# A gated scan, a routed MLP and a gated MLP: the gated MLP's rows in expert order, its first group prepared inside the last expert

## The chip, the cores and the metric

The kernel runs on one core of one Trainium2 chip. The metric is the device time in microseconds (us) of one launch; the profile adds one execution taken by the hardware profiler, whose trace gives start and length of each instruction on each engine: TensorE (PE, with its weight loads as PEld), VectorE (DVE), ScalarE (ACT), GpSimd (POOL) and SyncE (SP), which here only issues DMAs.

## The reference

Three stages in a row. A gated scan over 768 steps for 2 batches of 8 heads of width 48 gives 1536 token rows of 384. A routed MLP sends each row to one of 8 experts, and a gated MLP with an RMS norm works on the result:

```python
logits = x @ w_gate                       # [1536, 8]
expert_idx = np.argmax(logits, axis=1)    # first 384 (capacity) tokens of an expert are kept
h = np.maximum(np.einsum('ecd,edf->ecf', disp, w1), 0.0)   # d 384, f 1024
y = np.einsum('ecf,efd->ecd', h, w2)
out[i] = gate_w[i] * y[expert_idx[i], pos[i]]              # kept rows only, others 0
...
rms = np.sqrt(np.mean(x * x, axis=-1, keepdims=True) + 1e-06)
xn = x / rms * rms_g
g = xn @ w_gate                           # 384 x 1536
silu = g * (1.0 / (1.0 + np.exp(-g)))
return (silu * (xn @ w_val) @ w_out)      # 1536 x 384
```

Each row of the gated MLP depends on its own token only, so the rows can be worked on in any order if each is written to its own place.

## The kernel before

Precision: every large product is made of three TensorE matmuls on operands split into a high and a low part. ScalarE writes the high part (a copy), VectorE the low part (the difference); a staged weight buffer (S1, S2, S3) is free for its next load when both have read it.

**Scan and routing (to about 261 us).** The scan stores its rows to `x_scratch` in DRAM. VectorE then finds each token's expert and its position in it (`pos`), and TensorE turns this into the list of source rows per expert, `src_i`. At the end VectorE sets `more` to 1 if any expert has more than 256 tokens; the code for that case (the overflow branch, "more") is skipped with the data of the run.

**Experts (loop `expert(i, n)`, written for each engine; 8 experts, E = 8).** POOL gathers an expert's 256 rows in two indirect DMAs (L459) into LAND, two experts ahead. For one expert TensorE does 8 column tiles of the first product (9 matmuls of 256 columns each, L1423), then turns the next expert's rows (6 transposes, L1432, `turn_land`), then the second product (L1454) in two halves j = 0 and 1 of 24 matmuls of 384 columns, into banks 4 and 5. A first-product tile f waits from f = 4 on for VectorE's low part of tile f - 4. ScalarE splits W2 and the ReLU output in turns (L684, L686), then the next expert's x (L671) and W1 (L665), then one 384-column piece of the gated MLP's gate or value weights (L691, staged in S3); VectorE follows with the low parts (L1133, L1136, L1119, L1112, L1143). At the end VectorE copies each half (L1148) and ScalarE's queue stores it to `y_scratch` (L695). SP issues the weight loads in order, each behind the wait that frees its buffer: W1, W2 and the gate/value piece of the next expert.

**Between expert 6 and expert 7** VectorE computes, in eight short operations (L1155 to L1164), the place of each token in `y_scratch` (`slot_i`) and its gate weight (`gk`).

**Hand-over to the gated MLP.** After expert 7 each engine tests `more` and jumps over the overflow branch. SP loads the output weights (SO, L399) once W1 and W2 of expert 7 are split; ScalarE and VectorE split them into WO (L720, L1221). POOL waits for all y stores and gathers the token rows in token order, 16 chunks of 96 rows (L486). ScalarE sums the squares of a chunk (L729), takes the root (L734, which needs another function table, preloaded by the read of `unread`, L723), VectorE finishes the factor (L1186 to L1193) and scales the chunks (L1196), TensorE turns them (L1500, `turn_xn`), ScalarE and VectorE write the split XNT (L740, L1202).

**Gated MLP.** 4 groups g of 384 tokens. A group is 12 column tiles f of 18 matmuls of 384 columns (L1423; gate product in banks 2 and 3, value product in 4 and 5), each followed by SiLU on ScalarE (L759, yet another table), the product HF on VectorE (L1232) and its split HT (L745, L1208); then 3 output tiles of 36 matmuls (L1532), each copied by VectorE (L1214) and stored by SP (L403). TensorE starts tile f when HF of tile f - 2 is written. The next group's chunks are squared under f = 0 to 3, its root is taken at f = 5 (`TG2 + 1`), and its turn stands before tile f = 9 (`XN_AT`), its split right behind; the output products of a group wait for that split. The order of all this is written out by hand in each engine's program; nothing is planned at run time.

## Time and profile before

| what | value |
|---|---|
| median of 3 runs | 669.47 us (669.44 to 669.71) |
| profiled execution, span from first to last instruction | 668.0 us |
| its own time | the page gives the span alone |
| PE busy, share of the span | 529.0 us, 79% |
| DVE / ACT / POOL busy | 404.2 / 265.4 / 42.0 us |
| mean granted TensorE clock | 0.941 of full speed |
| DMA traffic | 67.87 MB, mean 102 GB/s |
| PE's share of the chain that ended last | 73% |

The span counts from the first to the last instruction. The busy shares are means over three stages that differ, so the stage around the edit has to be read from the chain of waits and the timeline. The chain is followed back from the last instruction: each piece is either work or the time of a wait. A bracket behind a timeline row is the engine's idle time ahead of it and what ended it. A granted clock of 1.00 is TensorE's 2.4 GHz, 0.50 is 1.2 GHz.

### The profile page before, as it was taken

The page shows a single profiled execution, that of the slowest core. Times are in us where ns is not written, and L with a number is a line of the kernel's source. Part 1 is how long each engine was busy: PE and PEld are TensorE (multiplying, and loading weights), DVE is VectorE, ACT ScalarE, POOL GpSimd, SP SyncE. Part 2 cuts the span into 40 slices and gives each one's busy share as a digit, 9 for nine tenths or more (in the row PEclk, how much of TensorE's full clock was granted, in tenths as well). Part 3 has the DMA queues.
Part 4 walks back from the last instruction along what each step waited for, and adds up shares of the span by engine and source line. Part 5 has one row for each costly group of instructions (what it writes and reads, how often), then busy time and mean ns, then how long its engine had stood idle before and what let it go on. Part 6 is the DMA issues. An engine that isn't in the chain of part 4 may idle for free.

```text
span 668.0 us, 9699 instructions
## 1 busy us (share of the span) xinstructions
PE 529.0 (79%) x3777; PEld 520.5 (78%) x3777; DVE 404.2 (61%) x686; ACT 265.4 (40%) x515; POOL 42.0 (6%) x59
## 2 busy tenths in 40 slices
PE   0049305059999992799999999199999999999998
PEld 0049304058999991699999998199999999999998
DVE  5799999996857657488878885524314402431331
ACT  2842127197211112466666663644215303511220
POOL 2000000000000003211111000620000000000000
PEclk9999997669999995699999999689999999999999
DMA  8990000116533213476777665310000000000000
GB/s 330 309 164 1 0 0 1 71 77 237 177 78 85 63 38 97 150 249 248 248 243 255 228 228 179 101 54 0 13 25 1 1 24 13 1 13 24 1 1 35
DMA packets 54395, 67.87 MB, mean 102 GB/s; under 512 B 25424, under 2 KB 44368, under 8 KB 53840
## 3 DMA queue, kind: packets, MB, share of 16 engines
q1 hardware_dynamic: 49456, 58.62, 28.2%
q0 software_dynamic: 1792, 5.51, 2.7%
q10 hardware_dynamic: 3104, 3.16, 1.3%
q8 instruction: 28, 0.46, 0.3%
q14 instruction: 15, 0.12, 0.1%
HBM read 53.12 MB, written 14.16 MB: 101 GB/s over the span
## 4 chain that ended last, share of the span: by engine, by line
PE 73%; DVE 4%; issue 3%; DMA 1%; ACT 1%; DVEq 0%; POOL 0%; POOLq 0%; ACTq 0%
PE bank L1423 33%; PE bank L1532 11%; PE bank L1454 10%; PE bank L1321 3%; PE bank L1382 3%; PE bank L1355 3%; PE bank L1384 3%; PE bank L1254 3%; PE bank L1367 1%; PE bank L1432 1%; DMA arena<-x_scratch,src_i 1%; DVE arena L871 1%; PE bank L1500 1%; PE bank L1409 0%; DVE arena L796 0%
## 5 line engine op out<-in xcount | busy, mean ns | idle before, releaser
L1423 PE MATMUL bank<-XNT,WG 128*128 128x384 f32 x432 | 84.5, 339 | 3.2 <-DVE XNT L1202 2.2
L1232 DVE TENSOR_TENSOR HF<-arena,bank 128x384 f32<-128x384 f32 x48 | 26.6, 554 | 99.0 <-PE bank L1423 97.5
L1423 PE MATMUL bank<-XNT,WV 128*128 128x384 f32 x432 | 83.1, 336 | 0.0
L1423 PEld LDWEIGHTS bank<-XNT,WG 128*128 128x128 f32 x432 | 76.6, 191 | 3.8 <-issue 2.5
L759 ACT ACTIVATE arena<-bank 128x384 f32<-128x384 f32 x48 | 23.6, 492 | 135.8 <-PE bank L1423 135.2
L1423 PEld LDWEIGHTS bank<-XNT,WV 128*128 128x128 f32 x432 | 76.3, 189 | 0.0
L1532 PE MATMUL bank<-WO,HT 128*128 128x384 f32 x432 | 75.5, 334 | 0.0
L1254 PE MATMUL bank<-ident,arena 128*96 128x128 f32 x192 | 29.5, 327 | 57.6 <-DVE arena L860 57.6
L1532 PEld LDWEIGHTS bank<-WO,HT 128*128 128x128 f32 x432 | 74.9, 188 | 0.0
L1254 PEld LDWEIGHTS bank<-ident,arena 128*96 128x96 f32 x192 | 26.2, 153 | 60.7 <-DVE arena L860 31.8
L1423 PE MATMUL bank<-XDT,W 128*128 128x256 f32 x576 | 72.1, 287 | 1.3 <-DVE XDT L1119 1.3
L1423 PEld LDWEIGHTS bank<-XDT,W 128*128 128x128 f32 x576 | 71.7, 196 | 1.7 <-issue 1.7
L1454 PE MATMUL bank<-W,HT 128*128 128x384 f32 x384 | 68.5, 336 | 0.0
L1454 PEld LDWEIGHTS bank<-W,HT 128*128 128x128 f32 x384 | 66.3, 188 | 0.0
L1276 PE MATMUL bank<-ident,arena 96*104 96x96 f32 x64 | 13.5, 371 | 42.1 <-DMA arena<-in_moe_w_gate_dram 42.1
L684 ACT ACTIVATE W<-S 128x384 fp32r<-128x384 f32 x64 | 33.2, 518 | 32.6 <-DVE arena L1148 32.6
L1214 DVE COPY arena<-bank 128x384 f32<-128x384 f32 x12 | 6.7, 558 | 63.4 <-PE bank L1532 63.4
L1276 PEld LDWEIGHTS bank<-ident,arena 96*104 96x104 f32 x64 | 11.1, 226 | 42.1 <-issue 42.1
L1133 DVE TENSOR_TENSOR W<-S,W 128x384 fp32r<-128x384 f32 x64 | 35.5, 555 | 7.5 <-ACT W L684 7.5
L1382 PE MATMUL bank<-arena 96*96 96x56 f32 x256 | 39.9, 247 | 0.0
L1384 PE MATMUL bank<-arena 96*96 96x56 f32 x224 | 37.3, 248 | 0.0
L459 POOL DMA_INDIRECT arena<-x_scratch,src_i x16 | 20.8, 1301 | 180.6 <-DVE src_i L1097 104.1
(167 smaller groups left out, 837.9 us busy)
## 6 DMA issues: line engine op xcount, KB each, us to landing
S<-in_moe_w_dram SPq DMA_DIRECT2D x32, 768.0 KB, 6.3
kh_scratch<-arena SPq DMA_DIRECT2D x4, 1152.0 KB, 4.2
arena<-kh_scratch SPq DMA_DIRECT2D x6, 576.0 KB, 4.8
y_scratch<-arena ACTq DMA_DIRECT2D x16, 192.0 KB, 5.6
arena<-in_a_re_dram SPq DMA_DIRECT2D x4, 576.0 KB, 7.4
arena<-in_a_im_dram SPq DMA_DIRECT2D x4, 576.0 KB, 8.5
arena<-in_q_dram SPq DMA_DIRECT2D x4, 576.0 KB, 13.4
arena<-in_k_dram SPq DMA_DIRECT2D x4, 576.0 KB, 16.9
```

The source lines that it names most:

```text
L459: pool.indirect_dma_start(out=LAND[:, e % 2, j, :], out_offset=None, in_=x_dram, in_offset=bass.IndirectOffsetOnAxis(ap=src_i[:, j, e:e + ...
L684: act.activation(W2[:, 0, f, :], S2[:, f, :], ACT.Copy).then_inc(s["w2_high"], 1)
L759: act.activation(SG[:, f % 2, :], bank[2 + f % 2][:, 0:TB], ACT.Silu)\
L1133: dve.tensor_tensor(W2[:, 1, f, :], S2[:, f, :], W2[:, 0, f, :].bitcast(fp32), ALU.subtract).then_inc(s["w2_ready"], 1)
L1232: dve.tensor_tensor(HF[:, f % 2, :], SG[:, f % 2, :], bank[4 + f % 2][:, 0:TB], ALU.mult)\
L1254: last = pe.transpose(bank[slot % 6][0:R, j * P:(j + 1) * P], src_b[:, g * TG + j].rearrange("p r d -> p (r d)"), ident[:])
L1276: last = pe.transpose(bank[g % 2][0:D + DW, j * C:(j + 1) * C], flat_v[:, at:at + D + DW], ident[0:C, 0:C])
L1382: last = pe.matmul(y, PR[:, c % 2, n, :], VVc[:, n, c, :], start=True, stop=(c == 0))
L1384: last = pe.matmul(y, QTc[:, n, c, :], ST[:, c % 2, n, :], start=False, stop=True)
L1423: last = pe.matmul(to, l, r, start=(n == 0), stop=(n == len(steps) - 1))
L1454: done = pe.matmul(bank[4 + j][:, 0:DM], HT[:, a, f, j * P:(j + 1) * P], W2[:, b, f, :], start=(f == 0 and k == 0), stop=(f == FT - 1 and ...
L1532: last = pe.matmul(bank[6 + n % 2][:, 0:DM], HT2[:, a, f, t * P:(t + 1) * P], WO[:, b, f, :], start=(f == 0 and k == 0), stop=(f == FT2 - ...
```

## The change

The diff does this:

- The gated MLP takes its rows ranked by expert. VectorE computes each token's rank (13 short operations behind expert 1; the eight operations of slot and gate weight move from before expert 7 to behind expert 0). A record of 12 bytes per token (slot, token number, gate weight) is scattered to the token's rank in `order_scratch` by 16 indirect DMAs of POOL, between the gathers for experts 4 and 5, and SP reloads the list as [128, 12, 3] behind its loads for expert 5.
- Rows are now gathered in 12 tiles of 128 rows. The first group needs rows of the first experts alone, so its gather waits for experts 0 to 4's y stores and for the last W1 split, whose buffer it lands in.
- In expert 7, ScalarE and VectorE do the squares, the root and the scaling of group 0 ahead of the last y copies; TensorE turns group 0 between the two halves of the second product; the split of XNT stands before the copy and store of the second half. The MLP's first two tiles wait for the copies that free banks 4 and 5.
- The squares have one scratch instead of two; a group's squares are at f = 5 to 7, the root at f = 8, the turn before f = 10.
- WO's split moves from the hand-over into tiles 1 to 4 of group 0. The preload of the root's table is gone.
- The overflow branch moves on all five engines from behind the experts to ahead of them; SP waits for `more` before its first gate piece.
- Output rows are scattered by POOL's indirect DMA to their tokens' places; SP issued plain stores before.
- The buffers are placed anew to make room.

```diff
-    XN_AT = 9
+    NT = NTOK // P
+    XN_AT = 10
     XN_BANK = (0, 1, 6)
-    NYG = 12
+    NYG = 2 * TO
...
+    order_dram = nc.dram_tensor("order_scratch", [NTOK, 3], i32).ap()
...
-        SO = placed("SO", 26112, FT2, DM, dt=fp32)
-        WO = placed("WO", 0, 2, FT2, DM)
-        XNT = [placed(f"XNT{n}", at, 2, KM, TB) for n, at in enumerate((9216, 26112))]
+        SO = placed("SO", 27264, FT2, DM, dt=fp32)
+        WO = placed("WO", 2304, 2, FT2, DM)
+        XNT = [placed(f"XNT{n}", at, 2, KM, TB) for n, at in enumerate((0, 21504))]
...
+        more_xt, more_h = region(39168, KM, P), region(39552, FT, P)
+
+        YG = [region(at, DM) for at in (26112, 26496, 26880, 23808, 24192, 51072)]
+        SG = region(24576, 2, TB)
+        OS = region(11520, 2, DM)
+        SQ = region(50688, DM)
 
         ident = sb("ident", [P, P])
...
             sp.wait_ge(s["onehot_ready"], 1)
+            sp.wait_ge(s["more_ready"], 1)
+            some = sp.value_load(more[0:1, 0:1], min_val=0, max_val=1)
+            with sp.If(some > 0):
+                for e in range(E):
+                    if e >= 1:
+                        sp.wait_ge(s["more_ydone"], e)
...
+                sp.wait_ge(s["more_ydone"], E)
...
+                if e == 5:
+                    sp.wait_ge(s["order_stored"], 16 * NX)
+                    sp.dma_start(order[:], order_p).then_inc(s["order_loaded"], 16)
+
             sp.wait_ge(s["w1_ready"], FT * E)
             sp.wait_ge(s["w2_ready"], FT * E)
             sp.dma_start(SO, moe2_w_out.rearrange("(t p) m -> p t m", p=P)).then_inc(s["wo_loaded"], 16)
...
             for n in range(2):
-                sp.wait_ge(out_stored[n], 16 + 16 * NTOK // P // 2)
+                sp.wait_ge(out_stored[n], 16 * NT // 2)
 
...
+            def fetch_y(g, rows=E * CAP):
+                for t in range(g * TO, (g + 1) * TO):
+                    pool.indirect_dma_start(
+                        out=YG[t % NYG], out_offset=None, in_=y_dram[0:rows],
+                        in_offset=bass.IndirectOffsetOnAxis(ap=order[:, t, 0:1], axis=0),
+                        bounds_check=rows - 1, oob_is_err=False).then_inc(yg_landed[t % NYG], 16)
+
...
+            fetch_x(0)
+            fetch_x(1)
+
             pool.wait_ge(s["more_ready"], 1)
             some = pool.value_load(more[0:1, 0:1], min_val=0, max_val=1)
...
+            for e in range(2, 5):
+                fetch_x(e)
+            pool.wait_ge(s["entry_ready"], 2)
+            pool.wait_ge(s["rank_ready"], 1)
+            for t in range(NX):
+                pool.indirect_dma_start(
+                    out=order_dram, out_offset=bass.IndirectOffsetOnAxis(ap=rank_i[:, t:t + 1], axis=0),
+                    in_=entry[:, t, :], in_offset=None,
+                    bounds_check=NTOK - 1, oob_is_err=False).then_inc(s["order_stored"], 16)
+            for e in range(5, E):
+                fetch_x(e)
+
+
+            pool.wait_ge(s["order_loaded"], 16)
+            pool.wait_ge(s["y_cleared"], 16)
+            pool.wait_ge(s["w1_ready"], FT * E)
+            pool.wait_ge(y_stored[0], 16 * MB * 4)
+            pool.wait_ge(y_stored[1], 16 * MB * 3)
+            fetch_y(0, 5 * CAP)
             for n in range(2):
                 pool.wait_ge(y_stored[n], MB * (16 + 16 * E // 2))
-            for t in range(NX):
-                if t >= NYG:
-                    pool.wait_ge(s["xn_turned"], KM * ((t - NYG) // TG2 + 1))
+            fetch_y(1)
+            for g in range(2, NTB):
+                pool.wait_ge(s["xn_turned"], KM * (g - 1))
+                fetch_y(g)
+            for t in range(NT):
+                pool.wait_ge(s["o_evac"], t + 1)
                 pool.indirect_dma_start(
-                    out=YG[:, t % NYG, :], out_offset=None, in_=y_dram,
-                    in_offset=bass.IndirectOffsetOnAxis(ap=slot_i[:, t:t + 1], axis=0),
-                    bounds_check=E * CAP - 1, oob_is_err=False).then_inc(yg_landed[t % NYG], 16)
-
-        FIRST_CONSTS, NCONST = 18, 23
+                    out=out, out_offset=bass.IndirectOffsetOnAxis(ap=order[:, t, 1:2], axis=0),
+                    in_=OS[:, t % 2, :], in_offset=None,
...
             w1_high(0, 0)
+
+            act.wait_ge(s["more_ready"], 1)
+            some = act.value_load(more[0:1, 0:1], min_val=0, max_val=1)
+            with act.If(some > 0):
...
             xdt_high(0, 0)
...
+            def sum_squares(t):
+                act.wait_ge(yg_landed[t % NYG], 16 * (t // NYG + 1))
+                if t >= 1:
+                    act.wait_ge(s["yg_ssq"], t)
+                act.activation(SQ, YG[t % NYG], ACT.Square, scale=gk[:, t:t + 1],
+                               accum_out=ssq[:, t:t + 1]).then_inc(s["yg_ssq"], 1)
...
+                if last:
+                    act.wait_ge(s["w2_ready"], FT * E)
+                    for t in range(TO):
+                        sum_squares(t)
+                    root(0)
 
                 for j in range(MB):
+                    if last and j == 1:
+                        act.wait_ge(s["rg_loaded"], 16)
...
-            act.activation(unread[:], gk[:, 0:1], ACT.Sqrt)
...
+                    if g == 0 and 1 <= f <= 4:
+                        if f == 1:
+                            act.wait_ge(s["wo_loaded"], 16)
+                        wo_high(f - 1)
 
                     if g + 1 < NTB:
-                        if f < TG2:
-                            sum_squares((g + 1) * TG2 + f)
-                        if f == TG2 + 1:
+                        if XN_AT - 5 <= f < XN_AT - 2:
+                            sum_squares((g + 1) * TO + f - (XN_AT - 5))
+                        if f == XN_AT - 2:
                             root(g + 1)
                         if f == XN_AT:
...
+                if last:
+                    root(0)
                 dve.wait_ge(y_stored[n], i * (16 * MB) + 16 * MB)
                 for j in range(MB):
+                    if last and j == 1:
+                        xn_low(0)
                     dve.wait_ge(s["y2_done"], nth(i, n, MB, j + 1))
                     dve.tensor_copy(YS[:, n, j, :], bank[4 + j][:, 0:DM]).then_inc(s["y2_evac"], 1)
...
-            with dve.Fori(0, E // 2 - 1) as i:
-                expert(i, 0)
-                expert(i, 1)
-            expert(E // 2 - 1, 0)
+            expert(0, 0)
...
-            dve.tensor_scalar(slot_i[:], slot, float(E * CAP), None, ALU.add).then_inc(s["slot_ready"], 1)
+            dve.wait_ge(s["consts_ready"], NCONST)
+            dve.scalar_tensor_tensor(out=entry[:, :, 0], in0=slot, scalar=float(E * CAP), in1=keep,
+                                     op0=ALU.add, op1=ALU.mult).then_inc(s["entry_ready"], 1)
...
-            dve.tensor_tensor(gk[:], gate, keep, ALU.mult).then_inc(s["gk_ready"], 1)
+            dve.tensor_tensor(entry[:, :, 2].bitcast(fp32), gate, keep, ALU.mult).then_inc(s["entry_ready"], 1)
+            expert(0, 1)
+
+
+            totals = run[:, :, NX - 1:NX].rearrange("p e t -> p (e t)")
+            link(dve.tensor_scalar(split[:, 1], totals, float(CAP), None, ALU.min))
+            link(dve.tensor_tensor(split[:, 0], totals, split[:, 1], ALU.subtract))
+            flat = "p w e -> p (w e)"
+            link(dve.tensor_tensor_scan(ahead.rearrange(flat), unit[:], split.rearrange(flat), 0.0,
+                                        ALU.mult, ALU.add))
+            link(dve.tensor_tensor(ahead, ahead, split, ALU.subtract))
+            for w, at in ((0, lost_at), (1, kept_at)):
+                link(dve.tensor_tensor(within, onehot, ahead[:, w:w + 1].broadcast_to([C, NX, E]), ALU.mult))
+                link(dve.tensor_reduce(at, within, AX, ALU.add))
+            link(dve.tensor_scalar(lost_at, lost_at, -float(CAP), None, ALU.add))
+            link(dve.tensor_tensor(kept_at, kept_at, lost_at, ALU.subtract))
+            link(dve.tensor_tensor(kept_at, kept_at, keep, ALU.mult))
+            link(dve.tensor_tensor(lost_at, lost_at, pos, ALU.add))
+            dve.tensor_tensor(rank_i[:], lost_at, kept_at, ALU.add).then_inc(s["rank_ready"], 1)
+
+            with dve.Fori(1, E // 2 - 1) as i:
+                expert(i, 0)
+                expert(i, 1)
+            expert(E // 2 - 1, 0)
...
-            turn_xn(0)
-            pe.wait_ge(s["wgv_ready"], E)
...
+                for j in range(MB):
+                    if last and j == 1:
+                        turn_xn(0)
...
+                    if g == 0 and f % (FT2 * 2 // E) == 0:
+                        pe.wait_ge(s["wgv_ready"], 2 * (f // (FT2 * 2 // E)) + 2)
+                    if n < 2:
+                        pe.wait_ge(s["y2_evac"], MB * E - 1 + n)
```

## Rows read from the trace of the kernel before

**Rows 1.** The page's first line.

```profile
span 668.0 us, 9699 instructions
```

**Rows 2.** Chain of waits in order of time, whole span: start, us, what.

```profile
273.70 10.62 PE bank L1423 x72
...
407.63 8.34 PE bank L1454 x48
...
433.92 8.69 PE bank L1423 x36
...
443.31 22.13 PE bank L1423 x126
...
494.56 28.08 PE bank L1423 x162
522.64 0.99 PE bank L1500 x12
...
665.15 0.56 DVE arena L1214
```

**Rows 3.** Timeline of expert 7: start, us, engine, line, operation.

```profile
391.84 3.83 DVE L1112 TENSOR_TENSOR W<-S,W 128x384 fp32r<-128x384 f32 x8
...
407.94 1.16 ACT L691 ACTIVATE WV<-S 128x1152 fp32r<-128x1152 f32 x1
...
409.13 1.36 DVE L1143 TENSOR_TENSOR WV<-S,WV 128x1152 fp32r<-128x1152 f32 x1 [0.63 <-ACT WV L691]
```

**Rows 4.** POOL's gathers of y, grouped by line: count | busy, mean ns | idle before.

```profile
L486 POOL DMA_INDIRECT arena<-y_scratch,slot_i x16 | 15.9, 992 | 65.3 <-DMA y_scratch<-arena 60.7 <-issue 4.6
```

**Rows 5.** POOL's gathers of x up to 290 us: instruction ns, and landing.

```profile
L459 POOL DMA_INDIRECT arena<-x_scratch,src_i x8: 997/998/4290, 261.7 to 286.7; - x8
...
DMA to landing us min/median/max: 2.9/4.4/8.7
```

**Rows 6.** Timeline of the hand-over to the MLP.

```profile
424.01 0.61 ACT L729 ACTIVATE arena<-arena,gk 96x384 f32<-96x384 f32 x1 [0.40 <-DMA arena<-y_scratch,slot_i]
424.53 0.19 ACT L729 ACTIVATION_READ_ACCUMULATOR arena<-arena,gk 96x1 f32 x1
...
428.06 0.17 DVE L1189 RECIPROCAL rr<-rms 96x4 f32<-96x4 f32 x1 [0.27 <-issue]
...
429.06 1.43 DVE L1196 TENSOR_SCALAR arena<-arena,fac 96x384 f32<-96x384 f32 x4
...
431.49 1.52 ACT L740 ACTIVATE XNT<-bank,rms_g 128x384 fp32r<-128x384 f32 x3 [3.46 <-PE bank L1500]
```

**Rows 7.** Timeline of the MLP's first tiles.

```profile
439.78 1.28 ACT L759 ACT_TABLE_LOAD   x1 [6.77 <-remote]
...
441.07 0.49 ACT L759 ACTIVATE arena<-bank 128x384 f32<-128x384 f32 x1
...
442.70 0.55 DVE L1232 TENSOR_TENSOR HF<-arena,bank 128x384 f32<-128x384 f32 x1 [8.93 <-PE bank L1423]
```

**Rows 8.** Timeline of the MLP's group 1.

```profile
515.74 1.41 DVE L1196 TENSOR_SCALAR arena<-arena,fac 96x384 f32<-96x384 f32 x4
...
527.82 1.66 DVE L1202 SCALAR_TENSOR_TENSOR XNT<-bank,rms_g,XNT 128x384 fp32r<-128x384 f32 x3
```

**Rows 9.** Timeline of VectorE behind the safe branch.

```profile
252.03 0.28 DVE L1057 TENSOR_REDUCE arena<-arena 96x16 f32<-96x128 f32 x1 [1.37 <-issue]
```

**Rows 10.** Stretches: busy (x) of PE, PEld, DVE, ACT, POOL, granted clock, DMA share, GB/s.

```profile
249.90:250.50 0.60, 0.00 (x0) 0.00 (x0) 0.07 (x1) 0.49 (x1) 0.00 (x0) 0.87 0.00 0
265.00:270.00 5.00, 0.00 (x0) 0.00 (x0) 0.00 (x0) 0.00 (x0) 4.01 (x4) 0.50 1.03 341
420.00:421.00 1.00, 0.00 (x0) 0.00 (x0) 1.00 (x2) 1.00 (x2) 1.00 (x1) 1.00 0.00 0
```

**Rows 11.** DMA issues: count, KB each, median us to landing.

```profile
arena<-in_v_dram SPq DMA_DIRECT2D x1, 2304.0 KB, 30.3
...
out_dram<-arena SPq DMA_DIRECT2D x12, 192.0 KB, 1.9
```

More of the change, by code:

```diff
@@ L242, in gated_scan_moe_glu_kernel @@
         lmax, choice, denom, gate, pos, late, place, keep, slot = (routed(NX) for _ in range(9))
+        kept_at, lost_at, rank = (routed(NX) for _ in range(3))
+        split, ahead = routed(2, E), routed(2, E)
         onehot_b = routed(NX, E, dt=bf16)
@@ L1222, in _ @@
                    .then_inc(s["wo_ready"], 1)
-            root(0)
-            xn_low(0)
             for g in range(NTB):
@@ L1434, in turn_land, with turn_xn @@
                     last.then_inc(s["land_turned"], 1)
+            def turn_xn(g):
+                if g >= 1:
+                    pe.wait_ge(s["o_evac"], (g - 1) * TO)
+                for t in range(TO):
+                    pe.wait_ge(s["xn_ready"], g * TO + t + 1)
+                    for m in range(KM):
+                        last = pe.transpose(bank[XN_BANK[m]][:, t * P:(t + 1) * P],
+                                            YG[(g * TO + t) % NYG][:, m * P:(m + 1) * P], ident[:])
+                        if t == TO - 1:
+                            last.then_inc(s["xn_turned"], 1)
             def expert(i, n, last=False):
```

253 lines of the change are left out of this document (107 added, 146 removed).

## The prediction

> **What bounds the kernel now.** I read the page's share table (TensorE busy four fifths of the span), then the chain of waits in order of time, then the timeline of the place that the diff edits, then the granted clock there. The profiled span is 668.0 us [rows 1]; the page gives no other time for that execution, so I set the span against the median of 669.47 us and carry the difference of 1.5 us unchanged. A change in the span is taken as the same change in the time, and 0.2% (1.3 us) is about what a measurement can tell from no change.
>
> The chain [rows 2] shows TensorE as the bound wherever it has data: expert 0 starts at 273.70, the second product of expert 7 runs 407.63 to 415.97, and the gated MLP needs 28.08 us for 9 column tiles, 3.12 each, without idle time. Between them is one hole. TensorE stops at 415.97, starts the MLP at 433.92 at half clock, and reaches its third tile (f = 2) only at 443.31; from there it is steady. The change aims at this hole. Its serial contents are the last y store, POOL's gathers, the squares, the root, the transposes and the split. The reader should take 443.31 as the mark: the forecast is the move of that instant, plus what changes behind it.
>
> **The last expert, instant by instant.** Up to the end of expert 7's first product nothing in the hole's new place differs; ScalarE copies the last gate/value piece 407.94 to 409.10, and VectorE splits it until 410.49 [rows 3]. The gather of group 0 is issued when the last W1 is split, at 391.84 + 3.83 = 395.7. It needs three POOL issues, the last 2 x 1.3 behind the first (0.99 busy and 4.6/15 idle each [rows 4]), and each lands 2.9 to 8.7 us after its issue [rows 5]: 407.0 at the worst. ScalarE reaches the squares at 409.10, so the gather costs nothing; its cover is 2 us at the worst landing, nearly 8 at the best.
>
> Squares: 0.61 each, the accumulator read ending 0.71 after the start [rows 6]. The scratch is now single, each waits for the read before it, so 0.80 apart: the third ends at 409.10 + 1.60 + 0.71 = 411.4. The root needs the other function table, 1.28 us, and then starts at once [rows 7]: 412.7, ending at 412.9. The VectorE chain from reciprocal to first scaling is 429.06 - 428.06 = 1.00 [rows 6], so scaling starts at 413.9; four 96-row chunks took 1.43, so three 128-row tiles of the same width take 1.07: ready at 414.3, 414.6, 415.0.
>
> TensorE comes to these transposes after half of the second product, at 407.63 + 8.34/2 = 411.8, or 411.6 by the issue of its matmuls, which runs 0.2 ahead of their ends. It idles from 411.6 to 414.3, **a new pause of 2.7 us**, then follows the tiles to 415.4. The second half runs to 419.6. Under it lie VectorE's late copy (415.0 to 415.6), ScalarE's store issue (to 416.2), the high parts (1.52 [rows 6]) and the low parts (1.66 [rows 8], starting one high part behind): done at 418.4, 1.2 us before TensorE wants them. The MLP's bank 5 is free when the last copy ends, 420.2, and is wanted at 422.7.
>
> So the MLP starts at 419.6, warm, and f = 2 starts 6.24 later, at 425.85. Against 443.31 that is -17.46. Before, the 7 tiles after the mark took 22.13 where 7 x 3.12 is 21.84 [rows 2]: another -0.3, as that start was still ragged. **Term 1: -17.8.**
>
> On the table load, row and page differ. The row has 1.28 us with an ACTIVATE 0.01 behind [rows 7]. The Trainium skill (ScalarE: Activation LUTs, What ACT_TABLE_LOAD costs) states a further drain, 2.66 us in all; by it the pause would be 1.4 longer and the sum 654.6. I take the row.
>
> **Ahead of the experts.** The overflow branch moves from behind the experts to here, on five engines, and SP now waits for it before it fetches the first gate piece, which before went out while the routing was computed and now goes at 262 to 263. One such skip left VectorE idle 1.37 us [rows 9]. The bound below is nothing: TensorE waits for x rows until past 270, while the split of expert 0's W1 (3.8 us, now from 262.6) ends at 266.4. The bound above comes from data: 0.59 MB now shares the DMA engines with the first W1 fetch and the x gathers, in a stretch already full at 341 GB/s [rows 10], 1.7 us of their time. The engines serve the queues side by side, so the gathers see little of it. **Term 2: +0.3**, bounds 0 and 1.7.
>
> **Between experts.** Eight small routing operations move from before expert 7 to behind expert 0, and 13 new ones (rank) stand behind expert 1: four of 96x128 at 0.3 [rows 9] and nine short ones at 0.2 (five such fill the 1.00 of the root's chain [rows 6]), 3.0 us on VectorE. TensorE's fifth column tile waits only for the first low part. Eight such took 1.6 us before expert 7, and its products ran on without a gap; 1.4 more just reaches that tile. **Term 3: +0.1**, bounds 0 and 1.5 (their whole excess).
>
> POOL then issues 16 scatters of 96 short records, near 1.26 each, 20 us, from 315 to 335, with the gather for expert 5 behind them. Expert 5's rows are wanted at about 355 (an expert takes (415.97 - 273.70 - 2.1)/8 = 17.5, and its rows are turned in the middle of the one before), so 335 + 1.3 + 4.4 leaves 14 us. SP's queue waits for them only after its fetches for expert 5, near 362; then the reload of the list, 1,536 short runs, goes in front of expert 6's weights. The v load, 12,288 runs, landed in 30.3 us [rows 11], so an eighth is 3.8. ScalarE wants W1 of expert 6 near 373, 11 us after 362, and TensorE's first product of expert 6 comes at 381: room for the list in front. Zero; cover about 4 us.
>
> **In the MLP.** WO's split moves under g = 0, f = 1 to 4, a quarter of the size of rows 3's pieces in each: ScalarE then has 1.16 and two operations of 0.5, VectorE 1.36 and two of 0.56, both under 3.12. The next group's squares, root and scaling start three tiles later. In group 1, f = 5 starts at 494.56 + 5 x 3.12 = 510.2 and the scaling at 515.74 [rows 8], 5.6 later; now it begins 5.6 after f = 8, while f = 10 comes at 6.24, and three tiles at 0.36 keep up with the transposes. The low parts ended at 529.48 [rows 8], where the output product starts at 522.64 + 0.99 + 9.36 = 532.99 by the chain; one column tile later they end 0.4 before it. **Term 4: 0**, bounds 0 and +1 (three groups of 0.3).
>
> **The end.** The 12 output stores go from SP to POOL as scatters. Eleven are hidden (6.24 us a tile, two buffers). The last is not: the copy ends at 665.71 and the span 2.3 later, with a landing of 1.9 [rows 2, 11]. An indirect DMA lands at least 2.9 after its issue [rows 5], so 1.0 more, and 0.1 for POOL's wake. **Term 5: +1.1**, bounds +0.5 and +2.6 (the median landing of 4.4, under load).
>
> **Sum:** -17.8 + 0.3 + 0.1 + 0 + 1.1 = -16.3; 669.47 - 16.3 = **653.2 us**, span 651.7.
>
> **The rivals.**
> - *The late first SiLU comes again.* Before, the first g product was done nine half-clock matmuls after 433.92, near 437.1, but the table load began at 439.78, and HF at 442.70, over 1 us after the SiLU; TensorE then idled 1.0 before f = 2 [rows 7]. The trace names no releaser. If 2.6 + 1.1 come again, HF is at 427.3 against 425.85: +1.4, **654.6**. Against it: the start is warm and no gathers run. Chance 0.20.
> - *The clock falls in the pause.* After dense 384-column products the grant stayed at 1.00 for 5 us of idle, until about 421; after the scan's short matmuls it fell within 0.6 us of the last [rows 10]. Here dense products precede, and 2.7 us is less than 5. If it falls, the price is that of the MLP's cold start before: 433.92 to 443.31 is 9.39, less 1.0 of idle and 6.24 of warm work, +2.1, **655.3**. Chance 0.08.
> - *The skips and the fetch behind them delay expert 0* by the upper bound: +1.4 over the sum, **654.6**. Chance 0.12. The Trainium skill (Runtime: NRT & Kernel Launch, Instruction fetch mechanics) speaks for it: a taken branch out of the loaded instructions must fetch its target first. The 1.37 us row agrees in kind.
> - *The table load costs its drain too:* a pause 1.4 longer, **654.6**. Chance 0.05, as the row contradicts it.
> - *Output scatters land like loaded gathers,* 4.4: **654.7**. Chance 0.06.
> - *The change doesn't do what it says:* group 0's rows are not in by 409.1, so that the wait stands inside expert 7. Each microsecond late costs one; even at 5 us late it is **658.2**. Chance 0.02.
> - *Slower: the record scatters are slow.* POOL's first gather took 4.29 us [rows 5]. If all 16 scatters did, with 0.3 between, they would end at 315 + 73 = 388; expert 5's rows would come at about 393 instead of 355, +38 on an idle TensorE: **691**. It decides from 2.9 us a scatter (315 + 51 + 5.7 = 355 + 16.3). Against it: all the other gathers took 1.0. Chance 0.04.
>
> **How the numbers follow.** The forecast has 0.43; the seven cases above 0.57. Low end: terms 2 and 3 at nothing, the tail at +0.5, the start as smooth as it can be: 651.8. High end: the cases of 654.6 to 655.3 and one more upper bound beside them (tail 1.5, fetch 1.4): 658.0. Left out are the two last cases and the stacking of three. Faster by over 0.2%: 0.94; within: 0.01; slower: 0.05.
>
> **What would show it.** In the changed profile: TensorE idle 2.5 to 3 us between the two halves of expert 7's second product, and none before the MLP; clock 1.00 through it; f = 2 about 17.5 us earlier than before, less what expert 0's start shifts; POOL's 16 scatters at 1 to 1.3 us, ending before 340; expert 0 starting within 0.5 us of 273.7; the end 3.3 us after the last copy. Wrong would be any idle time of TensorE beyond those, above all at f = 2, in expert 5, or before an output product.

## The result, and the profile after

The changed kernel takes **654.69 us** (median of 4 runs, 653.63 to 656.69), the kernel before 669.46 us beside it (669.21 to 669.71): ratio 0.9782 [0.9767, 0.9797]. The profiled execution took 654.24 us, its span is 652.5. The forecast was 653.2 in a range of 651.8 to 658.0: the sign and the size hold, and three of the five terms behind them do not.

The page's first line and its row of engines (busy us, share of the span, instructions):

```profile
span 652.5 us, 9679 instructions
...
PE 525.4 (81%) x3765; PEld 516.7 (79%) x3765; DVE 404.5 (62%) x695; ACT 262.6 (40%) x506; POOL 64.1 (10%) x85
```

The chain of waits of the changed kernel, in order of time (start, us, what), with the marks of [rows 2] as far as they exist again:

```profile
271.05 10.16 PE bank L1509 x72
...
312.51 4.55 PE bank L1509 x36
...
396.49 8.64 PE bank L1509 x72
...
405.44 1.16 ACT WV L754
...
408.81 1.28 ACT L734
...
411.83 1.21 PE bank L1528 x9
413.04 4.17 PE bank L1553 x24
417.21 31.20 PE bank L1509 x180
448.42 1.10 PE bank L1528 x9
...
645.27 0.57 DVE arena L1275
...
645.89 0.51 issue
646.40 1.21 POOLq L103
```

The hole between the last expert and the MLP is gone from the chain: where [rows 2] had 415.97 to 433.92 without a product, the chain leaves TensorE once, for ScalarE and VectorE between 405.13 and 411.83, while TensorE itself works until 409.29. The timeline of the same kernel shows that place, the start and the end (start, us, engine, line, operation):

```profile
261.63 1.20 POOL L461 DMA_INDIRECT arena<-x_scratch,src_i  x1 [103.95 <-DVE src_i L1133]
261.97 3.84 DVE L1161 TENSOR_TENSOR W<-S,W 128x384 fp32r<-128x384 f32 x8 [0.90 <-DVE more L1141]
262.14 0.40 SPq L385 DMA_DIRECT2D S<-in_moe_w_gate_dram  x1
...
312.51 4.55 PE L1509 MATMUL bank<-XDT,W 128*128 128x256 f32 x36 [0.37 <-DVE HT L1208]
...
404.96 4.33 PE L1553 MATMUL bank<-W,HT 128*128 128x384 f32 x24
...
410.11 0.20 ACT L734 ACTIVATE arena<-arena 128x3 f32<-128x3 f32 x1
...
411.83 1.21 PE L1528 MATMUL bank<-ident,arena 128*128 128x128 f32 x9 [2.54 <-DVE arena L1192]
...
418.85 1.28 ACT L791 ACT_TABLE_LOAD   x1 [3.96 <-PE bank L1509]
...
420.15 0.49 ACT L791 ACTIVATE arena<-bank 128x384 f32<-128x384 f32 x1
...
423.29 1.03 PE L1509 MATMUL bank<-XNT,WG 128*128 128x384 f32 x5
...
646.62 0.98 POOL L521 DMA_INDIRECT out_dram<-arena,order  x1 [5.26 <-DVE arena L1275]
```

The reader sees the new pause of TensorE ahead of the transposes (L1528), 2.54 us against 2.7 forecast, the root (L734) 0.02 behind its table load of 408.81, the SiLU (L791) 0.02 behind its own, and f = 2 at 423.29. At the start POOL's first gather takes 1.20 us where it took 4.29 [rows 5], and VectorE begins its split behind the branch, 0.34 later than the gather.

Cut at the same marks, the two spans compare so. The second product of expert 7 starts at 407.46 in the timeline of before (its piece in the chain [rows 2] 0.17 later). The marks "second product" and "f = 2" are starts in the timeline on both sides; where TensorE runs without a break, the chain puts the same start 0.16 later.

| stretch | before, us | after, us | move | forecast |
|---|---|---|---|---|
| up to expert 0 | 273.70 | 271.05 | -2.65 | +0.3 (term 2) |
| from there to expert 7's second product | 133.76 | 133.91 | +0.15 | +0.1 (term 3) |
| from there to f = 2 | 35.85 | 18.33 | -17.52 | -17.5 (term 1) |
| from there to the last copy | 221.84 | 221.98 | +0.14 | -0.3 and 0 (terms 1, 4) |
| from the last copy's start to the end | 2.85 | 7.23 | +4.38 | +1.1 (term 5) |
| sum | 668.0 | 652.5 | -15.5 | -16.3 |

POOL's record scatters, grouped by line, answer the rival that would have made the kernel slower: 16 at a mean of 1.07 us, the last at 333.1, not 4.29 each.

```profile
L499 POOL DMA_INDIRECT order_scratch<-entry,rank_i x16 | 17.1, 1069 | 14.4 <-DVE rank_i L1257 9.8 <-issue 4.6
```

So the questions for the runs were: what gave 2.65 us at the start, what took 4.4 at the end, what stalls expert 2, and why executions of one kernel differ by 3 us.

### The profile page after: what moved, and what is told of

Read it like the earlier page. It is cut to its first block, busy times and chain, and to the rows that moved or that the text cites. A ratio compares the mean times of both kernels' runs of the same rounds, so it can differ in the third digit from the quotient of the medians.

```text
span 652.5 us, 9679 instructions
## 1 busy us (share of the span) xinstructions
PE 525.4 (81%) x3765; PEld 516.7 (79%) x3765; DVE 404.5 (62%) x695; ACT 262.6 (40%) x506; POOL 64.1 (10%) x85
## 4 chain that ended last, share of the span: by engine, by line
PE 73%; DVE 5%; ACT 1%; issue 1%; DMA 1%; POOLq 0%; DVEq 0%; POOL 0%; ACTq 0%
PE bank L1509 33%; PE bank L1595 11%; PE bank L1553 10%; PE bank L1381 3%; PE bank L1442 3%; PE bank L1415 3%; PE bank L1444 3%; PE bank L1314 3%; DMA arena<-x_scratch,src_i 1%; PE bank L1427 1%; PE bank L1518 1%; DVE arena L907 1%; PE bank L1528 1%; PE bank L1469 0%; DVE arena L905 0%
## 5 line engine op out<-in xcount | busy, mean ns | idle before, releaser
L1509 PE MATMUL bank<-XNT,WG 128*128 128x384 f32 x432 | 82.9, 335 | 0.0
L791 ACT ACTIVATE arena<-bank 128x384 f32<-128x384 f32 x48 | 23.6, 492 | 134.6 <-PE bank L1509 134.6
L1205 DVE TENSOR_TENSOR W<-S,W 128x384 fp32r<-128x384 f32 x64 | 35.4, 553 | 6.1 <-ACT W L747 6.1
L1161 DVE TENSOR_TENSOR W<-S,W 128x384 fp32r<-128x384 f32 x64 | 30.8, 552 | 2.4 <-ACT W L700 1.5
```

The lines of the kernel that those rows point to most:

```text
L791: act.activation(SG[:, f % 2, :], bank[2 + f % 2][:, 0:TB], ACT.Silu)\
L1161: dve.tensor_tensor(W1[:, 1, :, fs], S1[:, :, fs], W1[:, 0, :, fs].bitcast(fp32), ALU.subtract).then_inc(s["w1_ready"], 1)
L1205: dve.tensor_tensor(W2[:, 1, f, :], S2[:, f, :], W2[:, 0, f, :].bitcast(fp32), ALU.subtract).then_inc(s["w2_ready"], 1)
L1509: last = pe.matmul(to, l, r, start=(n == 0), stop=(n == len(steps) - 1))
```

## Experiments

### The end: who stores the last tile

**e1_sp_last.** The last tile goes from SP, as a plain store to a scratch tensor, the other eleven stay scatters. It leaves out 128 rows of the output.

```
+            sp.wait_ge(s["o_evac"], NT)
+            sp.dma_start(last_dram, OS[:, (NT - 1) % 2, :]).then_inc(s["last_stored"], 16)
             ...
-            for t in range(NT):                       (POOL's scatters)
+            for t in range(NT - 1):
```

> The changed kernel with its last output tile stored by SP's plain DMA to a scratch tensor (the scatters of the other 11 tiles stay); left out: the last 128 rows of the output. In the changed kernel the span ends 6.7 us after the last copy, before it was 2.3. Theory A: what is long is the end of the last POOL scatter itself (its issue 1.0, its landing, and some 3.3 us behind the landing): then the end is 2.3 after the last copy again, the span near 648 and the time near 650.3. Rival B: having software DMAs in flight at all in the MLP's last stage costs at the end, whoever stores the last tile: the end stays over 5 us and the time near 654. Rival C: the end is long for another reason (order of the waits at the end of SP's program): no change.

**e2_sp_all.** All twelve tiles from SP, in rank order, and POOL's scatter loop gone; the output's rows are not put back in token order.

```
+            for t in range(0, NT):
+                sp.wait_ge(s["o_evac"], t + 1)
+                sp.dma_start(out_t[t], OS[:, t % 2, :]).then_inc(out_stored[t % 2], 16)
```

> The changed kernel with all 12 output tiles stored by SP's plain DMA at their place in rank order; left out: the reordering of the output rows. Theory A and rival B: the end is 2.3 us after the last copy, time near 650.3, the column tiles of the MLP unchanged. If e1 is slow and this fast, B holds. If the output scatters also slow the MLP itself, this one is faster than e1 by more than 0.3 us.

e1 took 651.31 us (650.34 to 652.26; ratio 0.973 [0.9713, 0.9747]), e2 651.47 (649.49 to 654.34; 0.9746 [0.971, 0.9782]). The timeline of e1's end:

```profile
647.57 0.56 DVE L1279 COPY arena<-bank 128x384 f32<-128x384 f32 x1 [5.69 <-PE bank L1599]
648.15 0.34 SPq L408 DMA_DIRECT2D last_scratch<-arena  x1
```

In both runs the span ends 2.4 us behind the last copy (e1: 648.13 to 650.5; e2: 646.53 to 648.9), against 6.7 (645.83 to 652.5) in the changed kernel. One scatter, the last, carries the whole 4.3; the eleven ahead cost nothing: from the MLP's first matmul to the end of the last copy all three kernels take 228.8 us.

**e8_tail_probe.** The changed kernel, and behind its last scatter one more SP store, which waits for that scatter.

```
+            sp.dma_start(last_dram, OS[:, 0, :]).then_inc(s["last_stored"], 16)
+            sp.wait_ge(s["last_stored"], 16)
```

> The changed kernel with one plain SP store to a scratch tensor behind SP's last waits for the output stores; its issue time shows when the last scatter's semaphore has come. The scatter's data move within 2.6 us of its issue, at 649.2, but the span ends at 652.5. Theory A1: the semaphore comes with the data and the rest is the end of POOL's software queue or program: SP issues the probe near 0.3 us behind the data, and the span still ends 6.7 us after the last copy. Theory A2: the semaphore itself is late by about 3 us: the probe is issued near 6.5 us after the last copy and the span ends 2 us later than that.

657.48 us, span 655.7 (one execution). The timeline of its end:

```profile
648.51 0.56 DVE L1278 COPY arena<-bank 128x384 f32<-128x384 f32 x1 [5.69 <-PE bank L1598]
649.87 0.98 POOL L524 DMA_INDIRECT out_dram<-arena,order  x1 [5.26 <-DVE arena L1278]
652.52 0.34 SPq L409 DMA_DIRECT2D last_scratch<-arena  x1
```

SP passes its wait 1.7 us after POOL's instruction has ended (650.85), so the scatter is done by then; the store behind it lands 1.9 later, at 654.4, and a program that ends on such a store would end at 654.8 (2.3 behind the issue, as before the change). The span ends at 655.7, which is 4.85 behind POOL's instruction, as in the changed kernel (647.60 to 652.5: 4.90). The added store cost nothing.

**e12_tail_plain.** The last tile from POOL, but as a plain transfer to a scratch tensor (leaves out 128 rows of the output).

```
-            for t in range(NT):
+            for t in range(NT - 1):
             ...
+            pool.wait_ge(s["o_evac"], NT)
+            pool.dma_start(last_dram, OS[:, (NT - 1) % 2, :]).then_inc(out_stored[(NT - 1) % 2], 16)
```

> The changed kernel with its last output tile issued by POOL as a plain transfer to a scratch tensor, in place of the scatter by record number (leaves out the last 128 rows of the output). The end of the changed kernel lies 4.9 us behind POOL's last scatter instruction, and so it does where an SP store was put behind it. If it is POOL's own queue that ends late whatever the kind of transfer, the span ends about 6 to 6.7 us after the last copy here too. If it is the scatter by index, it ends about 2.4 to 3.5 us after the last copy, as with SP's store.

652.99 us, span 651.3 (one execution). The timeline of its end, then the stretches behind it (busy of PE, PEld, DVE, ACT, POOL, granted clock, DMA share, GB/s):

```profile
644.90 0.56 DVE L1278 COPY arena<-bank 128x384 f32<-128x384 f32 x1 [5.69 <-PE bank L1598]
645.75 0.61 POOL L527 DMA_DIRECT2D last_scratch<-arena  x1 [4.76 <-DVE arena L1278]
```

```profile
647.00:648.00 1.00, 0.00 (x0) 0.00 (x0) 0.00 (x0) 0.00 (x0) 0.00 (x0) 1.00 0.41 151
648.00:649.00 1.00, 0.00 (x0) 0.00 (x0) 0.00 (x0) 0.00 (x0) 0.00 (x0) 1.00 0.00 0
```

The data has moved by 648, and the span goes on to 651.3: 5.8 behind the copy, 4.9 behind POOL's instruction. It is POOL's transfer, not the index. The 0.9 us that it saves against the scatter is a shorter instruction (0.61 for 0.98) that starts 0.5 sooner. What holds the program's end in the last 3 us isn't in the trace.

### The start: VectorE and POOL's first gather

**e3_w1_first.** VectorE splits the first W1 ahead of its overflow branch, as it did before the change.

```
-            [the overflow branch, 15 lines]
             ...
             w1_low(0, 0)
+            [the overflow branch, 15 lines]
             xdt_low(0, 0)
```

> The changed kernel with VectorE's split of expert 0's W1 ahead of its overflow branch, as before the change; all else as changed. POOL's first gather took 4.3 us before and 1.2 us after, and expert 0 starts 2.6 us earlier after. Theory F1: a POOL DMA whose issue begins while VectorE already runs the W1 split is held up by it; the branch leaves VectorE idle for 0.9 us at just that time. Then here the first gather takes about 4.3 us again, expert 0 starts near 273.7 and the time rises by 2.5 to near 657.2. Rival F2: the length has to do with POOL's own program (place of its code, first call): it stays 1.2 us and the time near 654.7.

**e4_before_pause.** The kernel before, with a wait and a register load of VectorE in front of its W1 split.

```
             dve.tensor_copy(more[:], load[0:1, 1:2]).then_inc(s["more_ready"], 1)
+            dve.wait_ge(s["more_ready"], 1)
+            dve.value_load(more[0:1, 0:1], min_val=0, max_val=1)
```

> The kernel before with one load of the overflow flag added on VectorE ahead of its split of expert 0's W1, so that VectorE idles 0.9 us there; the value isn't used. F1: POOL's first gather takes 1.2 us instead of 4.3, expert 0 starts 2.5 us earlier, the time is near 667.0. F2: the gather stays at 4.3 us and the time at 669.5, as the split has slack.

e3: 661.04 us (658.46 to 661.45; 0.9868 [0.9842, 0.9893]), expert 0 at 275.55. e4: 666.21 (665.05 to 666.27; 0.9952 [0.9934, 0.997]), expert 0 at 270.25 instead of 273.70. Timeline of the kernel before, of e3, then of e4:

```profile
261.11 3.82 DVE L1112 TENSOR_TENSOR W<-S,W 128x384 fp32r<-128x384 f32 x8
261.72 4.29 POOL L459 DMA_INDIRECT arena<-x_scratch,src_i  x1 [104.13 <-DVE src_i L1097]
```

```profile
260.88 3.82 DVE L1146 TENSOR_TENSOR W<-S,W 128x384 fp32r<-128x384 f32 x8
261.52 4.26 POOL L461 DMA_INDIRECT arena<-x_scratch,src_i  x1 [103.95 <-DVE src_i L1133]
```

```profile
261.64 1.21 POOL L459 DMA_INDIRECT arena<-x_scratch,src_i  x1 [104.22 <-DVE src_i L1097]
261.79 3.84 DVE L1114 TENSOR_TENSOR W<-S,W 128x384 fp32r<-128x384 f32 x8 [0.69 <-DVE more L1105]
```

Shown both ways, in e3 against the changed kernel and in e4 against the one before: where the split starts 0.6 ahead of the gather, the gather takes 4.26 to 4.29 and ends 1.1 behind the split; where it starts 0.15 to 0.34 behind it, the gather takes 1.2. Two instructions that change no result bring expert 0 of the kernel before 3.45 us forward and save it 3.2 us (2.0 to 4.4 by the interval). The Trainium skill (SBUF — State Buffer, SBUF: two separate sides) says that a VectorE instruction with two SBUF inputs and a POOL instruction that reads SBUF exclude each other from one pair of ports, and that the one that starts first holds it for the whole instruction. The first gather agrees in kind, not in length: it ends behind all eight split instructions of 0.55 us. The changed kernel's second and third, at 263.14 and 264.64 in the middle of the eight, took 1.20 and 1.10. There rule and trace part, and the trace decides: only the first is held up. That the running split holds up the first gather is shown; by what means is not.

e3 came out 3.8 above the 657.2 expected. Its span is 7.2 longer than the changed kernel's: 4.50 are expert 0's start, 1.15 more have come by expert 7's second product (410.61 for 404.96), 1.03 of them in expert 0's first product, and 1.5 are a fall of the granted clock in the last expert, told below.

The two also size what I had named as term 2. With the gather slow, the change's start (late gate fetch, skips) puts expert 0 1.85 us later (275.55 against 273.70), with it fast 0.8 (271.05 against 270.25). The skip itself is small: VectorE idles 0.90 us ahead of the split with it, and 0.69 in e4, with the wait and the load alone.

**e7_wgv_early.** The changed kernel, the MLP's first gate weights asked for before SP waits for its branch.

```
+            fetch_wgv(0)
             sp.wait_ge(s["more_ready"], 1)
             some = sp.value_load(more[0:1, 0:1], min_val=0, max_val=1)
             ...
-            fetch_wgv(0)
```

> The changed kernel with SP's first gate piece fetched before SP waits for the overflow flag, as before the change. With VectorE's idle time kept, expert 0 started at 271.05 in the changed kernel and at 270.25 in the run of the kernel before with that idle time added; with the split first and the fetch late it started at 275.55, against 273.70. Theory R: the late fetch shares the DMA engines with the x gathers and costs 0.8 to 1.8 us: here expert 0 starts near 270.2 and the time is near 653.9 or less. Rival S: the gathers' own spread makes the difference and the fetch costs nothing: no change.

655.7 us (653.46 to 656.53; 0.9806 [0.9784, 0.9828]): no gain in the total. The second gather of x, from issue to landing, in the chains of the changed kernel and of e7:

```profile
263.14 5.71 DMA arena<-x_scratch,src_i
```

```profile
262.91 4.84 DMA arena<-x_scratch,src_i
```

In the three profiles with the gate fetch early and the first gather fast (e4, e7, and e10 below) this landing takes 4.83 to 4.88 us and expert 0 starts at 269.94 to 270.25; in the nine with the fetch behind the branch it takes 5.30 to 6.33, and expert 0 starts at 270.56 to 271.62. So the late fetch does delay expert 0, by 0.3 to 1.7 us. What that is worth in the total stays open, as expert 0's first product blurs it: it ends at 280.14 in e7, at 281.21 in the changed kernel, but anywhere from 280.8 (e12) to 282.6 (e8) in kernels with the late fetch, and at 281.06 in e10 with the early one.

The granted clock is what makes that product long or short. Stretches of the kernel before (busy of PE, PEld, DVE, ACT, POOL, granted clock, DMA share, GB/s):

```profile
274.00:278.00 4.00, 4.00 (x21) 4.00 (x21) 1.05 (x3) 0.90 (x3) 0.49 (x1) 0.54 0.30 90
278.00:282.00 4.00, 4.00 (x36) 4.00 (x36) 3.38 (x8) 3.08 (x8) 0.00 (x0) 1.00 0.20 16
```

Expert 0 begins at a granted clock of 0.50 and goes on at 1.00. Estimated from the means of such stretches, the rise comes 4.0 us into the product before, 2.9 in the changed kernel (0.53 from 273 to 274, 1.00 behind it), 5.5 in e1 (0.50 from 270 to 276, 0.95 in the next microsecond). The later experts' first products, at 1.00 throughout, take 8.63; this one takes 10.62, 10.16 and 11.31.

### Expert 2 and the thirteen rank operations

**e9_rank_split.** The first six go between the two output copies of expert 1, the rest stay.

```
+                    if j == 1 and between:
+                        between()
             ...
-            expert(0, 1)
+            expert(0, 1, between=rank_first)
```

> The changed kernel with the thirteen rank operations split in two lots, the first six (up to the first sum) put between the two output copies of expert 1 and the rest where they were. Theory (the operations in one lot, 3.3 us, make VectorE 0.6 us late for the sixth W1 piece of expert 2): the wait of TensorE inside expert 2's first product goes (9.20 us from its first matmul to the next product falls to about 8.65) and the span is 0.5 shorter. Rival (the wait is the DMA queue's, the record scatters start there too): the same 9.2 us. Neither can be read from the total against a scatter of 1 to 3 us between executions, only from the trace.

654.87 us (653.06 to 656.46; 0.9791 [0.9765, 0.9816]), as the changed kernel. In the changed kernel expert 2's first product took 9.20 (307.86 to 317.06), with VectorE named behind the 0.37 of idle time above. The chain of waits of e9 has it in one piece:

```profile
308.06 8.63 PE bank L1517 x72
316.69 0.66 PE bank L1526 x6
```

VectorE's lot of rank operations was the cause, and 0.57 us its price.

### The pause inside the last expert

**e5_turn_late.** The transposes of group 0 stand before f = 4 of the second half, not before the half.

```
-                    if last and j == 1:
-                        turn_xn(0)
                     for f in range(FT):
+                        if last and j == 1 and f == 4:
+                            turn_xn(0)
```

> The changed kernel with TensorE's turn of group 0 not between the halves of expert 7's second product but after four of the eight row blocks of the second half, 2.1 us later in its program. In the changed kernel TensorE idled 2.5 us ahead of the turn; in two of four profiles so far the granted clock fell to half within that pause and the work behind it took 1.6 us longer. Theory P: TensorE now reaches the turn near the time that the scaled rows are ready, so the pause is under 0.8 us, the clock stays at 1.00, and the MLP starts when the split is done, 1.2 to 1.4 us earlier against the first product's end: time near 653.0, with a smaller spread. Rival Q: the pause doesn't matter, as the split only moves from behind the second half to ahead of the MLP: the MLP starts no earlier, time near 654.7.

**e6_sqrt_early.** A square root of one column ahead of the last expert brings the table load there.

```
+            act.activation(unread[:], tiny_bias[:], ACT.Sqrt)
             expert(E // 2 - 1, 1, last=True)
```

> The changed kernel with a dummy root ahead of expert 7 on ScalarE, so that the root's table is loaded before the squares. If the table load of 1.28 us lies on the path: TensorE's pause before the turn shrinks from 2.5 to 1.3 us, the MLP starts 1.3 us earlier and, if a shorter pause also keeps the clock up, the time is near 653.0 with a small spread. Rival: the load only changes place and some copy in between loads the other table back, or VectorE is the later of the two: no change, 654.7.

e5: 653.91 us (652.88 to 654.24; 0.9772 [0.9749, 0.9794]); from the second product's start to the MLP's first matmul it takes 10.75 us (405.82 to 416.57), where the changed kernel takes 12.09 (404.96 to 417.05). e6: 653.27 (653.16 to 653.9; 0.9768 [0.9747, 0.979]); 11.00 (404.94 to 415.94), the root without a table load between. The pause ahead of the transposes in e5, then in e6:

```profile
412.69 1.21 PE L1528 MATMUL bank<-ident,arena 128*128 128x128 f32 x9 [0.46 <-DVE arena L1192]
```

```profile
410.73 1.21 PE L1530 MATMUL bank<-ident,arena 128*128 128x128 f32 x9 [1.46 <-DVE arena L1194]
```

Each takes what its part of the path holds, -1.34 and -1.09. That is read from the traces; the totals can't tell either kernel from the changed one, as the intervals overlap.

The profiles of e1, e3, e8 and e9 show something that the one of the changed kernel does not. Chain of waits of e1, then its stretches:

```profile
412.50 2.11 PE bank L1532 x9
414.61 4.87 PE bank L1557 x24
419.49 31.20 PE bank L1513 x180
```

```profile
409.50:412.40 2.90, 0.46 (x3) 0.14 (x1) 1.38 (x8) 1.47 (x2) 0.00 (x0) 1.00 1.06 392
412.40:413.50 1.10, 1.00 (x5) 1.00 (x6) 1.10 (x4) 0.00 (x0) 0.00 (x0) 0.60 1.07 377
413.50:415.60 2.10, 2.10 (x10) 2.10 (x9) 0.77 (x3) 1.31 (x3) 0.00 (x0) 0.50 0.65 230
```

The granted clock falls to 0.50 about when the transposes begin (in e1 0.1 us behind their start; in e3, e8 and e9 0.1 to 0.6 ahead of it, within the pause), and they and the first products behind them take 6.99 us to the MLP's start instead of 5.38 (411.83 to 417.21): +1.6; in e9 6.73, +1.35. Of the nine profiles that have this pause of 2.5 us, four show the fall (e1, e3, e8, e9) and five don't (the changed kernel, e2, e7, e11, e12). The idle time ahead of the transposes is 2.54 us in all nine.

**e10_combined** takes away all that was found, except the scatter at the end: the split rank lots of e9, the early table of e6, the transposes before f = 3 of the second half, the early fetch of e7, and ScalarE's high parts ahead of its store issue.

```
+                        if last and j == 1 and f == 3:
+                            turn_xn(0)
             ...
-                    if last and j == 1:               (ScalarE's xn_high(0))
+                    if last and j == 0:
```

> Everything that the runs so far showed to be left on the path taken away at once, with the scatter at the end kept: the split rank lots (-0.55), the square-root table loaded ahead of the last expert (alone -1.1 from its first product to the MLP), the turn put into the second half of the last product (alone -1.35; with the table both together about -2.1, since the pause is then gone and only the VectorE half of the turned rows is waited for), and the MLP's first gate weights asked for before SP's safe branch (-1.1). Sum -3.7 from a span of 652.5: 648.8, time 650.6, ratio to before 0.973. If the clock's fall in the pause is what scatters the changed kernel's executions by up to 3 us, then these executions, which have no pause over 1 us there, should lie within about 1 us of each other, and the mean advantage over the changed kernel is 4 to 5 us. If the scatter is something else, they scatter as before, with a lower mean by 3.7 only.

**e11_control** is the changed kernel again, beside e10.

> The changed kernel again on this chip, beside the combined one: 653.5 to 657, ratio 0.978, with one or more executions some 1.6 us above the others if the clock's fall in the pause of the last expert explains the scatter.

e10: **650.59 us** (650.25 to 650.87, five runs; 0.973 [0.9715, 0.9745]). e11: 654.32 (654.11 to 656.39: 654.11, 654.24, 654.40, 656.39; 0.9795 [0.9772, 0.9817]). The chain of waits of e10:

```profile
404.37 5.73 PE bank L1563 x33
410.10 1.11 PE bank L1538 x9
411.21 2.61 PE bank L1563 x15
413.82 31.20 PE bank L1519 x180
```

TensorE has no idle time between the last expert and the MLP: 9.46 us from the second product's first matmul to the MLP's (404.20 to 413.66) against 12.09. The expected 650.6 was met, but with other shares: 2.63 here for 2.1, 0.57 in expert 2, and 0.15 for 1.1 up to the end of expert 0's first product.

The five executions of e10 lie within 0.6 us. With the pause of 2.5 us the executions of a kernel spread by 1.9 (e1) to 4.9 (e2), with the 1.46 of e6 by 0.7, with the two short pauses of e5 by 1.4; the mean advantage of e10 over e11 is 4.15 (650.63 against 654.79). The mean granted clock of each execution points the same way: 0.958 in e2's fastest and 0.950 in its slowest, 0.953 to 0.955 in all five of e10. That fits the clock as the source of the scatter, but it is an inference, and the pause need not be the only place: expert 0's first product differs by 1.2 us between profiles, and the kernel before, which doesn't have this pause, spread by 2.3 beside e10.

## Why the prediction was right, and where not

**Term 1, the move of f = 2 (-17.5): right.** -17.52 measured, with its working: the third square ended at 408.79, 2.6 sooner than the 411.4 written, as the expert runs 2.5 sooner, the pause 2.54 for 2.7, the SiLU without delay. The -0.3 beside it, the ragged start's share of the following seven tiles, came too (the ten tiles in one piece of the chain above take 31.20, which is 3.12 each), and yet from f = 2 to the last copy the kernel is 0.14 slower. What took it back stands in the chain: the three turns have nine transposes of 128 rows and take 1.10 each, 0.99 before [rows 2], which I had not priced, and the other 0.16 are the marks, as said at the table.

**Term 2, ahead of the experts (+0.3): wrong in sign,** -2.65, outside the bounds of 0 and +1.7 that I set. Two effects, and I had only one. The delay is real, 0.8 (e4) to 1.85 (e3), and where the first gather is fast it comes from the gate fetch (e7): I had written that the gathers see little of it, and the second one lands 0.5 to 1.5 later. What I excluded without a reason was a gain of the start: the row with 4.29 us beside 1.0 for every other gather stood in [rows 5], and I used it as a bound for the scatters only, without asking which instruction ran beside it. Had I asked, the split at 261.11 was beside it, and the change moves exactly that split behind a wait. e4 prices the cure at -3.45.

**Term 3, between experts (+0.1): mechanism right, price too small.** The low part that the fifth column tile waits for, that of the first (L1208), is late by the rank lot: the lot took 3.1 us (308.35 to 311.44) for my 3.0, and TensorE lost 0.57 (e9 gives it back). That the stretch moved by only +0.15 is luck: the first product of expert 0 came out 0.46 shorter (10.16 for 10.62), as its clock rose 2.9 us into it and not 4.0. Over the profiles here that product took 10.12 to 11.31; what decides when the clock rises stays open.

**Term 4 (0): held** within its bounds; the turns' 0.11 a group is all that the chain shows.

**Term 5, the end (+1.1): mis-sized,** +4.38, above its upper bound of 2.6. I priced a landing, and the landing is no longer than priced (2.6 us by the DMA issues, 2.9 in the sum). The end of the program isn't the landing: it came 4.85 to 4.94 us behind POOL's last transfer instruction in every kernel with one at the end (the changed one, e3, e5 to e12), and 2.3 to 2.4 behind the last copy where SP has it. The 0.1 for POOL's wake, which no row had shown, was short as well: POOL's instruction starts 0.79 behind the copy's end, SP's store in e1 0.02. Copy 0.56, 0.79 to the instruction, the instruction 0.98 and 4.90 behind it make the 7.23.

Terms 2 and 5 missed by -2.95 and +3.3 and cancel to +0.3. That is luck: with either alone the span would have been 3 us off, where it came within 0.8.

**The rivals.** The late first SiLU did not come: SiLU at 420.15, 0.02 behind its load. The table load's drain did not come: the root ran 0.02 behind the load's 1.28 us. By the 2.66 us of the Trainium skill (ScalarE: Activation LUTs, What ACT_TABLE_LOAD costs) it would have run 1.4 later; no profile here shows that. The clock's fall, to which I gave 0.08, came in four of nine profiles, at 1.35 to 1.6 instead of 2.1. My reason against it, that 5 us of idle time had left the clock at 1.00 in [rows 10], was one observation of a thing that goes either way. Whether it lifted the median of 654.69 above the profiled 654.24 is not shown. The delay of expert 0 is real (above), but comes from the fetch, not from the skips, and was masked. Scatters that are slow, or land late: no. The kernel does what it says.

## What to carry to other kernels

When one instruction of a kind takes four times what its equals take, look for what ran beside it before you use the row as a bound: a wait of 0.7 us in front of a VectorE loop was worth 3.2 here. Let the last transfer of a program leave from SP, not from POOL, if its addresses allow it: 4.3 us from the last copy to the end here, 3.2 to 3.4 between the medians of e1 and e2 and that of the changed kernel. And fill a pause of TensorE even where it looks free: here a pause of 2.5 us cost 2.6 directly and the clock in some executions, and the version without it, without expert 2's stall and with the early fetch, is 3.7 us faster than the changed kernel and repeats within 0.6.

## What the runs showed of the hardware

- A VectorE loop of eight subtractions that is already running holds up POOL's first gather to its end (4.26 and 4.29 us; 1.20 and 1.21 when the gather goes first). Later gathers issued in the middle of the loop took 1.0 to 1.2 (e4, the changed kernel). Why only the first is held up stays open.
- A weight fetch beside POOL's gathers delays their landing: 4.83 to 4.88 us in three profiles with that fetch earlier, 5.30 to 6.33 in nine with it alongside.
- A program whose last transfer is issued by POOL ends 4.9 us behind that instruction, for an indirect and for a plain transfer alike, and over 3 us after the data has moved. An SP store that waited for the scatter fitted wholly under it (e8).
- Around the end of a pause of 2.5 us behind dense products the granted clock fell from 1.00 to 0.50 in four profiles of nine. Its rise to 1.00 in expert 0's first product came 2.9 to 5.5 us into it. What decides either stays open.
